# First pair of heads split in three pieces, bias tables on ScalarE

## What was changed

Pair 0 is loaded, cast and subtracted in three pieces (256 queries and 320 key columns per head, two steps each), all casts on ScalarE, the third one ahead of step 0's exponentials; VectorE makes the first piece's low parts before it finishes the distance table, the second's right after it, and the third's between its steps 1 and 2. The parts of later pairs are made in three pieces too, with a wait for each piece, and ScalarE casts q for the next pair behind its steps t = 2, 3 and 4. All bias tables are made by ScalarE, those of the next pair behind t = 1 and 3. GpSimd's memsets of the slopes leave the start. (Parts of the diff for another range of n_global and n_local, not run here, are left out.)

```diff
@@
-    FIRST = 2 * STEP
+    PIECE = 2 * STEP
+    PIECES = TB // 2
+    CAST_Q_AT, BIAS_AT = (2, 3, 4), (1, 3)
@@
+        def keys_of(c):
+            return slice(c * PIECE, (c + 1) * PIECE)
+
+        def queries_of(c):
+            return slice(c * WIN, (c + 1) * WIN)
+
+        def pieces_up_to(n, c):
+            return 3 * (PIECES * (n - 1) + c + 1)
@@ sync
+            def load_piece(c, landed):
+                sp.dma_start(k_raw[0][:, :, keys_of(c)], kT[0, :, :, keys_of(c)]).then_inc(landed, 16)
+                sp.dma_start(q_raw[0][:, :, queries_of(c)], qT[0, :, :, queries_of(c)]).then_inc(landed, 16)
@@
-            load_qk(0)
+            load_piece(1, qk_second)
+            load_piece(2, qk_in[0])
             load_v(0)
             load_qk(1)
@@
-                            sp.wait_ge(lo_first, 4)
-                        late_enough(sp, parts, 3 * n)
+                            sp.wait_ge(lo_first, 6)
+                        late_enough(sp, parts, pieces_up_to(n, PIECES - 1))
@@ tensor, scores(g)
-                if t == 0:
-                    if n == 0:
-                        pe.wait_ge(lo_first, 2)
+                c, within = divmod(t, 2)
+                if within == 0:
+                    if n > 0:
+                        pe.wait_ge(parts, pieces_up_to(n, c))
                     else:
-                        pe.wait_ge(parts, 3 * n)
-                if g == 2:
-                    pe.wait_ge(lo_first, 4)
+                        pe.wait_ge(lo_first, 2 * (c + 1))
@@ scalar
             act.wait_ge(qk_first, 32)
-            act.copy(q_parts[:, 0, :, 0:WIN], q_raw[0][:, :, 0:WIN]).then_inc(hi_first, 1)
-            act.copy(k_parts[:, 0, 0, :, 0:FIRST], k_raw[0][:, :, 0:FIRST]).then_inc(hi_first, 1)
+            split_piece(0)
+            act.wait_ge(qk_second, 32)
+            split_piece(1)
@@
-                    act.activation(bias[:, h, :], dist[:, :], ACT.Copy, scale=slope(h)).then_inc(bias_first, 1)
+                    prepare_bias(h)
+                act.wait_ge(qk_in[0], 32)
+                split_piece(2)
@@
                         exponentials(g)
-                        if g == 0:
-                            split_rest()
-                        if g % TB == 0 and g // TB + 1 < PAIRS:
-                            split_q(g // TB + 1)
+                        n, t = divmod(g, TB)
+                        if t in CAST_Q_AT and n + 1 < PAIRS:
+                            split_q(n + 1, CAST_Q_AT.index(t))
+                        if t in BIAS_AT and 2 * n + 2 < H:
+                            prepare_bias(2 * n + 2 + BIAS_AT.index(t))
@@ vector
-            dve.wait_ge(dist_ready, 7)
+            dve.wait_ge(dist_ready, 6)
@@
+            split_piece(0)
             link(dve.scalar_tensor_tensor(reach, reach, out_of_reach, rel, ALU.mult, ALU.add))
             dve.scalar_tensor_tensor(dist[:, :], key, nl, reach, ALU.max, ALU.min).then_inc(dist_done, 1)
+            split_piece(1)
@@
                         if g == 1:
-                            split_rest()
+                            split_piece(2)
@@ gpsimd
-                pool.tensor_copy(k_parts[:, par, 0, :, :], k_raw[par][:, :, :]).then_inc(parts, 1)
...
+                for c in range(PIECES):
+                    pool.tensor_copy(k_parts[:, par, 0, :, keys_of(c)], k_raw[par][:, :, keys_of(c)]).then_inc(parts, 1)
+                    pool.wait_ge(parts, pieces_up_to(n, c) - 2)
+                    low_part_of_k(par, c).then_inc(parts, 1)
+                    pool.wait_ge(q_hi, PIECES * (n - 1) + c + 1)
+                    low_part_of_q(par, c).then_inc(parts, 1)
@@
-                for h in range(2, H):
-                    prepare_bias(h)
```

More of the change, by code:

```diff
@@ L223, in build @@
         qk_first = sem("qk_first")
+        qk_second = sem("qk_second")
         qk_in = [sem(f"qk_in{i}") for i in range(2)]
@@ L230, in build @@
         parts = sem("parts")
-        bias_first = sem("bias_first")
         bias_ready = sem("bias_ready")
@@ L397, in begin @@
                 link = linked((FULL_T + B * H // 2 * FULL) * t)
-                dve.wait_ge(f_const, 2)
+                dve.wait_ge(f_const, 3)
                 link(dve.tensor_scalar(f_near[:, :], f_rel[:, :], nl, None, ALU.is_lt))
@@ L435, in full_pool @@
         def full_pool(pool):
-            pool.wait_ge(lo_first, 2)
+            pool.wait_ge(lo_first, 4)
+            pool.wait_ge(qk_second, 32)
             for i in range(2):
@@ L439, in full_pool @@
             pool.wait_ge(v_in[0], 16)
+            for h in range(H):
+                last = pool.memset(slopes[:, h:h + 1], slope(h))
+            last.then_inc(f_const, 1)
             pool.iota(f_rel[:, :], [[-1, S]], base=0, channel_multiplier=1,
@@ L1126, in load_qk @@
             def load_qk(n):
[L1127 to L1130, removed]
+                sp.dma_start(k_raw[n % 2][:, :, :], kT[n, :, :, :]).then_inc(qk_in[n % 2], 16)
+                sp.dma_start(q_raw[n % 2][:, :, :], qT[n, :, :, :]).then_inc(qk_in[n % 2], 16)
+            def load_piece(c, landed):
+                sp.dma_start(k_raw[0][:, :, keys_of(c)], kT[0, :, :, keys_of(c)]).then_inc(landed, 16)
+                sp.dma_start(q_raw[0][:, :, queries_of(c)], qT[0, :, :, queries_of(c)]).then_inc(landed, 16)
             def load_v(n):
@@ L1137, in load_consts @@
                 sp.dma_start(v_raw[:, :], moe_V).then_inc(const_in, 16)
-            sp.dma_start(q_raw[0][:, :, 0:WIN], qT[0, :, :, 0:WIN]).then_inc(qk_first, 16)
-            load_qk(0)
+            sp.dma_start(q_raw[0][:, :, queries_of(0)], qT[0, :, :, queries_of(0)]).then_inc(qk_first, 16)
+            load_piece(1, qk_second)
+            load_piece(2, qk_in[0])
             load_v(0)
@@ L1160, in _ @@
                 sp.wait_ge(v_in[0], 16)
-                sp.wait_ge(lo_first, 2)
+                sp.wait_ge(qk_second, 32)
+                sp.wait_ge(lo_first, 4)
                 sp.wait_ge(dist_done, 1)
@@ L1294, in _, with split_piece, split_q, prepare_bias @@
             act.dma_start(limits[:, :], limits_of).then_inc(limits_in, 16)
-            act.dma_start(k_raw[0][:, :, 0:FIRST], kT[0, :, :, 0:FIRST]).then_inc(qk_first, 16)
+            act.dma_start(k_raw[0][:, :, keys_of(0)], kT[0, :, :, keys_of(0)]).then_inc(qk_first, 16)
             act.wait_ge(const_ready, 1)
             act.copy(inv[:, 0:2], ones[:, 0:2]).then_inc(table_in, 1)
+            def split_piece(c):
+                act.copy(q_parts[:, 0, :, queries_of(c)], q_raw[0][:, :, queries_of(c)]).then_inc(hi_first, 1)
+                act.copy(k_parts[:, 0, 0, :, keys_of(c)], k_raw[0][:, :, keys_of(c)]).then_inc(hi_first, 1)
             act.wait_ge(qk_first, 32)
-            act.copy(q_parts[:, 0, :, 0:WIN], q_raw[0][:, :, 0:WIN]).then_inc(hi_first, 1)
-            act.copy(k_parts[:, 0, 0, :, 0:FIRST], k_raw[0][:, :, 0:FIRST]).then_inc(hi_first, 1)
[L1302 to L1307, removed]
+            split_piece(0)
+            act.wait_ge(qk_second, 32)
+            split_piece(1)
+            def split_q(n, c):
                 act.wait_ge(qk_in[n % 2], 32 * (n // 2 + 1))
                 late_enough(act, qk_done, TB * (n - 1))
-                act.copy(q_parts[:, n % 2, :, :], q_raw[n % 2][:, :, :]).then_inc(q_hi, 1)
+                act.copy(q_parts[:, n % 2, :, queries_of(c)], q_raw[n % 2][:, :, queries_of(c)]).then_inc(q_hi, 1)
+            def prepare_bias(h):
+                act.activation(bias[:, h, :], dist[:, :], ACT.Copy, scale=slope(h)).then_inc(bias_ready, 1)
             def exponentials(g):
@@ L1395, in _, with split_piece @@
             link(dve.scalar_tensor_tensor(reach, rel, nl, far, ALU.is_ge, ALU.max))
+            def split_piece(c):
+                cut = q_parts[0:D, 0, :, queries_of(c)]
+                dve.wait_ge(hi_first, 2 * c + 1)
+                dve.tensor_tensor(cut, q_raw[0][0:D, :, queries_of(c)], cut.bitcast(F32), ALU.subtract).then_inc(lo_first, 1)
+                dve.wait_ge(hi_first, 2 * c + 2)
+                dve.tensor_tensor(k_parts[:, 0, 1, :, keys_of(c)], k_raw[0][:, :, keys_of(c)],
+                                  k_parts[:, 0, 0, :, keys_of(c)].bitcast(F32), ALU.subtract).then_inc(lo_first, 1)
+            split_piece(0)
             link(dve.scalar_tensor_tensor(reach, reach, out_of_reach, rel, ALU.mult, ALU.add))
             dve.scalar_tensor_tensor(dist[:, :], key, nl, reach, ALU.max, ALU.min).then_inc(dist_done, 1)
[L1398 to L1409, removed]
+            split_piece(1)
             def score(g):
@@ L1418, in score @@
                     head = 2 * n + h
[L1419 to L1422, removed]
+                    if t == 0 and head < H:
+                        dve.wait_ge(bias_ready, head + 1)
                     dve.tensor_tensor_reduce(TS[g % 3][:, h, 0:w], score_bank[g % 2][:, h * WIN:h * WIN + w],
@@ L1500, in _ @@
                       allow_small_or_imprecise_dtypes=True).then_inc(dist_ready, 1)
-            for h in range(H):
```

(14 more changed lines are left out.)

## What the kernel has to compute

```python
scores = scale * np.matmul(q, k.transpose(0, 1, 3, 2))
...
dist = np.where(is_global & ~is_local, float(n_local), np.abs(rel).astype(np.float32))
slopes = 2.0 ** (-8.0 * (np.arange(H, dtype=np.float32) + 1) / H)
bias = -slopes[:, None, None] * dist[None, :, :]
scores = scores + bias[None, :, :, :]
scores = np.where(keep, scores, -1000000000.0)
...
return np.matmul(a, v).astype(np.float32)
```

## Where the time went without the edit

| what | value |
|---|---|
| median of 3 runs | 637.74 us (636.46 to 639.27) |
| profiled execution, its own time | 639.32 us |
| span of that execution in the trace | 637.6 us |
| busy: TensorE / VectorE / ScalarE / GpSimd | 589.8 / 267.7 / 240.2 / 129.0 us |
| TensorE's first matmul starts | 8.47 us |
| VectorE, low parts of the rest of pair 0 | 1.60 us (q, 11.73) and 1.47 us (k, 13.26) |
| ScalarE, casts of the rest of pair 0 | 1.03 us (q, 10.67) and 1.25 us (k, 11.60) |
| ScalarE, cast of pair 1's q | 1.48 us, from 14.44 us, when the load landed |
| ScalarE, one bias table (128x384) | 0.52 us |
| GpSimd, pair 1: k cast, k low, q low | 1.79, 4.29, 3.41 us (from 15.37, 17.24 and 21.48 us) |
| step 2's bias and minimum on VectorE start | 16.04 us |

### Profiler output for the unedited kernel

How to read it: one execution, slowest core, us unless ns; L and a number is a source line. 1 busy time by engine, 2 the same in 40 slices (tenths; PEclk the granted TensorE clock), 3 DMA queues, 4 the chain that set the end, 5 groups by cost and what they waited for, 6 DMA issues and landing times.

```text
span 637.6 us, 9537 instructions
## 1 busy us (share of the span) xinstructions
PE 589.8 (92%) x3238; PEld 519.3 (81%) x3239; DVE 267.7 (42%) x564; ACT 240.2 (38%) x401; POOL 129.0 (20%) x132
## 2 busy tenths in 40 slices
PE   2899999999999999999999999645999999999995
PEld 1899898898889999899999999544787887888884
DVE  5366556634321121212212111784837178457321
ACT  4578777333211011111111101605735276537121
POOL 7979960000000000000000000002322232122121
PEclk9799999999999999999999999855999999999998
DMA  7688621442300000100001120525857159471110
GB/s 276 262 275 302 217 101 35 165 133 100 99 33 18 0 1 1 50 1 1 0 1 50 52 80 2 181 67 185 323 200 268 69 188 343 134 267 33 45 45 24
DMA packets 24708, 73.79 MB, mean 116 GB/s; under 512 B 2863, under 2 KB 3391, under 8 KB 24672
## 3 DMA queue, kind: packets, MB, share of 16 engines
q1 hardware_dynamic: 21584, 65.37, 29.1%
q0 software_dynamic: 2672, 7.62, 3.5%
q10 hardware_dynamic: 416, 0.33, 0.2%
HBM read 67.02 MB, written 7.34 MB: 117 GB/s over the span
## 4 chain that ended last, share of the span: by engine, by line
PE 82%; DVE 7%; issue 4%; POOL 3%; ACT 1%; DMA 1%; ACTq 1%; DVEq 0%; POOLq 0%
PE bank L461 62%; PE bank L1222 3%; PE bank L1234 3%; PE bank L1256 2%; PE bank L1255 2%; DVE wbuf L617 2%; PE bank L943 2%; PE bank L505 2%; PE bank L528 1%; POOL bias L1523 1%; PE bank L542 1%; PE bank L916 1%; ACT wbuf L613 1%; PE bank L882 1%; DMA xs<-mixed,take 1%
## 5 line engine op out<-in xcount | busy, mean ns | idle before, releaser
L461 PE MATMUL bank<-uT,wbuf 128*128 128x384 f32 x768 | 147.2, 340 | 0.0
L461 PE MATMUL bank<-wbuf,hid 128*128 128x512 f32 x576 | 145.2, 396 | 0.4 <-DVE hid L735 0.4
L461 PEld LDWEIGHTS bank<-uT,wbuf 128*128 128x128 f32 x768 | 136.2, 188 | 7.8 <-issue 3.0
L735 DVE SCALAR_TENSOR_TENSOR hid<-bank,hid 128x384 fp32r<-128x384 f32 x64 | 35.7, 558 | 208.6 <-ACT hid L698 208.6
L461 PEld LDWEIGHTS bank<-wbuf,hid 128*128 128x128 f32 x576 | 105.9, 188 | 21.3 <-issue 0.7
L698 ACT ACTIVATE hid<-bank 128x384 fp32r<-128x384 f32 x64 | 31.5, 492 | 230.6 <-PE bank L461 230.6
L461 PE MATMUL bank<-wbuf,xT 128*128 128x512 f32 x360 | 91.1, 403 | 1.7 <-DVE xT L1032 1.7
L461 PE MATMUL bank<-wbuf,hT 128*128 128x512 f32 x360 | 89.7, 398 | 2.5 <-DVE hT L1050 2.3
L461 PEld LDWEIGHTS bank<-wbuf,xT 128*128 128x128 f32 x360 | 68.4, 194 | 15.9 <-issue 2.1
L461 PEld LDWEIGHTS bank<-wbuf,hT 128*128 128x128 f32 x360 | 65.3, 188 | 16.2 <-DVE wbuf L617 2.2
L1074 POOL IOTA rev<- 128x96 f32 x1 | 0.3, 294 | 302.7 <-PE bank L461 302.7
(11 more groups left out here) (175 smaller groups left out, 638.1 us busy)
## 6 DMA issues: line engine op xcount, KB each, us to landing
raw<-in_w_dram SPq DMA_DIRECT2D x32, 512.0 KB, 3.4
late_raw<-in_w_dram SPq DMA_DIRECT2D x32, 512.0 KB, 5.0
raw<-in_w_ch_dram SPq DMA_DIRECT2D x16, 512.0 KB, 3.8
k_raw<-in_kT_dram SPq DMA_DIRECT2D x7, 960.0 KB, 4.8
vs<-in_vw_dram SPq DMA_DIRECT2D x8, 715.0 KB, 4.4
q_raw<-in_qT_dram SPq DMA_DIRECT2D x7, 768.0 KB, 7.2
mixed<-x SPq DMA_DIRECT2D x12, 256.0 KB, 2.1
k_raw<-in_kT_dram SPq DMA_DIRECT2D x1, 640.0 KB, 5.2
```

The costliest lines, as they stand in the source:

```text
L461: last = pe.matmul(dst, lhs[a], rhs[b_], start=start and i == 0, stop=stop and i == 2)
L735: dve.scalar_tensor_tensor(hid[i % 2][:, 1, :], bank[3 + i % 2][:, 0:BN], 0.0, hid[i % 2][:, 0, :].bitcast(F32), ALU.max, ALU.subtract).th ...
```

## On the chip

The edit saved 0.82% of the run time.

The changed kernel takes 631.79 us, median of 5 executions (631.31 to 633.74), where the kernel before took 636.46 us beside it (median of 5, 636.09 to 639.27). The ratio is 0.9918, with a 95% interval of 0.9891 to 0.9945: 0.8% faster, about 5 us. The profiled execution took 633.74 us; its span in the trace is 632.1 us.

A forecast was written before the change was run, and what follows sets the result against it. TensorE was taken as the bound, busy throughout once the pipeline runs, so time saved at the start moves everything forward. 6.6 us plus 3.2 us, less 1 to 2 us, net 8.3: 637.7 - 8.3 = 629.4 us, range 625.5 to 634.0.

The forecast's parts named there:

- Pair 1 starts 6.6 us earlier.: Start of attention: with a third of its parts enough, pair 1 starts at 18.3 us, not 24.9, 6.6 us earlier.
- The two halves of the term: Before pair 1: GpSimd's first piece ready near 17.6 us; VectorE scores pair 0's third step near 13 us, before 16.
- The first two steps of pair 1 at the upper clock, 3.2 us.: Behind pair 1's wait: two steps escape the 1.2 GHz clock, saving about 2 x (3.4 - 1.8) = 3.2 us.
- ScalarE, with six more tables and smaller casts, costs 1 to 2 us of the gain.: ScalarE, busy 17 of 20 us, gets some 3 us more work, which gives back 1 to 2 us.
- The way to end slower: Steady attention: ScalarE and GpSimd slower than TensorE's 1.8 us a step, waits lower its clock; about 642 us, slower 0.03.
- the clock term: Pair 1's first two steps run at the upper clock instead of the lower, saving about 3.2 us.

## Review

### Why the prediction was right, and which of its terms were not

The main cause of the measured outcome: TensorE can start pair 1 (step 6, the seventh of the 48 steps) when a third of its operand parts is made, not all. With the changed kernel's later pairs made whole again, and ScalarE's cast of q placed so that GpSimd does not wait for it, the time was 638.51 us, 1.0003 (0.9990 to 1.0017) of the kernel before: the whole gain hangs on this part. That does not make it the only part: with the pieces in place, pair 0 in two parts as before put the last scores of attention 1.4 us later, and the bias tables back on GpSimd 0.85 us. The pieces of the later pairs alone, without the other two parts, were not run. With the whole change, the first scores of pair 1 start at 18.82 us and not at 25.37, and the last scores of attention start at 96.29 us and not at 101.78 (both against an execution of the kernel before whose clock did not fall in attention). What lies behind attention was not made faster, and most of the earlier end of attention goes through to the end of the kernel.

The forecast was 629.4 us, 8.3 us of gain, in a range of 625.5 to 634.0, with 0.90 on faster. The time was 631.79 us and the gain 0.8%, about 5 us: direction and range held, the size was too large. Term by term:

- *Pair 1 starts 6.6 us earlier.* Right: 25.37 - 18.82 = 6.55 us without the clock's fall in the kernel before, 6.1 us in the two executions profiled first. The two halves of the term were right as well. GpSimd's first piece took 3.53 us from the landing of the load at about 14.5 us (forecast: 3.2 from 14.4), and VectorE, which makes the third piece's low parts between its steps 1 and 2, scored step 2 at 12.09 us (forecast: near 13). The remaining wait ahead of step 2 was 0.89 us, where it was 4.24. With pair 0 alone as before, step 6 fell back to 21.19 us and the time to 633.55 us (the interval of its ratio touches the changed kernel's, so the step's time carries this more than the median).
- *The first two steps of pair 1 at the upper clock, 3.2 us.* This is the step that failed. The effect is real and had the right size: the first two steps of pair 1 took 6.71 us in the profiled execution of the kernel before and 3.64 us in another execution of the same kernel whose clock did not fall there, 3.07 us less, and the spans were 637.6 and 634.6 us. But the prediction took it for a part of every execution. In 10 of 39 further executions of the unchanged kernel (6 of 10, 3 of 16 and 1 of 13 in three sets) the mean clock was 0.971 and the time 636.1 to 636.4 us, and the one of them that was profiled had no fall; the other 29 took 637.2 to 639.5 us at 0.963 to 0.970, and 19 of these 637.2 to 638.4 us, which is above the ten by less than such a fall costs in full. Of the five that the change was compared with, three took 636.1 to 636.5 us. So a term read from one of the slowest executions was booked in full on a median that holds little of it. How much it holds varies: in two of the sets the kernel before had medians of 637.70 and 638.17 us, and beside those the gain might have come out larger; the changed kernel was not run there. The profiled execution had its own time, 639.32 us, 1.6 us over the median of 637.74 known then, which was a warning sign.
- *ScalarE, with six more tables and smaller casts, costs 1 to 2 us of the gain.* Right in size, wrong in engine. From step 8, the first behind the slow stretch of the kernel before, to the last scores the changed kernel takes 73.85 us, where the kernel before takes 101.78 - 29.01 = 72.77. With the low part of q cut down to one column in the pairs 2 to 7, so that GpSimd is out of the way, and ScalarE as busy as ever, it takes 72.92 us, and 72.92 us again where pair 0 was in two parts and TensorE came for GpSimd's pieces 2.4 us later. So about 0.9 us are lost to GpSimd, whose pieces take 3.53 us each, 10.6 us a pair, where TensorE at 6 steps needs 10.2. Putting the bias tables back on GpSimd did not help either: it started pair 1 0.9 us later and the last scores came 0.85 us later.
- *The way to end slower* was TensorE's waits for GpSimd or ScalarE pulling the clock down in steady attention. The waits came, of 0.15 and 0.18 us, and the clock stayed at 1.00 there. A fall came elsewhere, at the end of attention, in the profiled execution of the changed kernel; the prediction had no term for it.

The sum as measured, without falls in attention: 6.55 us at the start of pair 1, less 1.1 us until the last scores, is 5.5 us, of which 4.6 to 4.7 us reach the end (636.34 or 636.46 us to 631.79). Beside the forecast's 8.3 us, the clock term is missing with 3.2 us, and some 0.8 us are lost behind attention, where the forecast had nothing; against that the loss within attention was 0.4 us smaller than the 1.5 us in the sum.

The profiled execution of the changed kernel is the slowest of its five (633.74 us, mean clock 0.964, where the other four have 0.969 to 0.971 and 631.31 to 632.62 us). From its last scores to the mixer's first second-layer matmuls it takes 110.55 - 96.29 = 14.26 us, where the kernel before takes 11.77 us in both of its traces, so its fall from 102.1 to 108.9 us cost about 2.5 us. The rest of the kernel takes 521.6 us from there, where the kernel before takes 521.0 and 521.4; why is open. A trace of the changed kernel without that fall was not taken. Whether the change makes the fall likelier is open too. Of the eight traces, the three with a fall at the end of attention (6.8 us at 0.50 in the changed kernel, about 3.4 us with the tables back on GpSimd and with the low part of q cut down) are the three with both pair 0 in three pieces and later pairs in pieces, and the five others, the kernel before among them, have the clock at 1.00 there. But that is one trace of each kernel and two of the one before, and the gaps at that place are alike: in the changed kernel TensorE is busy for 1.21 and then 1.66 of 2 us each, in the kernel before for 1.34 and 1.52.

### What to carry to other kernels

When one engine prepares operands for another a whole batch ahead, hand them over in the units in which they are eaten: here the first third was enough to start, and speeding up the batch before it was worth nothing without that. Sum the preparing engine's instructions over a batch, with the price of cutting them, and put it beside the time in which the batch is consumed: 10.6 us against 10.2 is a new limit. It is small here, 0.9 us in all, because it counts for some pairs only: from 62 us on TensorE has other matmuls between the scores (its steps come up to 2.64 us apart), and no wait for GpSimd is recorded any more. And before a slow-clock stretch from one trace goes into a sum, compare that execution's own time and mean clock with the others': it may be there in some executions only.

### What the runs showed of the hardware

- A gap does not always cost the clock. Ahead of pair 1, 2.87 us of idle TensorE were followed by 6.8 us at 0.50, and 1.46 us in another execution of the same kernel by none; these two gaps differ in length. At the end of attention the gaps were nearly alike: TensorE busy for 1.48 and then 1.38 of 2 us each was followed by about 3.4 us at 0.50 where the low part of q was cut down (98 to 102 us), and by none where the later pairs were made whole (106 to 110 us). The Trainium skill, "TensorE: Matmul & The Clock Gate", section "HAM oscillation — how this bites in real kernels", says that waits between matmuls can throw TensorE back to its cold clock, the lower level; the falls behind waits of 2.87 and 4.66 us agree with that. What decides at the shorter gaps these runs do not show.
- The landing of a load moves such gaps: ScalarE could start on pair 1's q at 14.44 us in one execution and at 15.74 us in another of the same kernel (GpSimd began pair 1 only 0.4 us later, as its bias tables kept it until 15.4 us). Its exponentials, which stand behind that cast, came 1.3 us later, TensorE waited 0.40 us for them and made step 4's four score matmuls in 1.20 us instead of 0.73, and pair 0's step 5 was 1.9 us later.
- One subtraction of 128x640 took 1.55 us on GpSimd and 0.81 us on VectorE, 1.9 times. The Trainium skill, "Trainium Architecture — The Big Picture", section "The five engines, in one table", calls GpSimd two times slower than VectorE for streaming elementwise work; the traces agree. Cutting GpSimd's work in three raised the sum of a pair from 9.5 us (24.84 - 15.37) to 10.6 us: 1.1 us for six more instructions and their waits.
